# Hidden rows of a token tile: turned on TensorE, or in 32x32 blocks on VectorE with an exchange through memory

**Profiler page.** One profiled execution on the slowest core, in us unless ns is written; L12 is line 12 of the kernel. 1 busy time (PEld: TensorE's weight loads), 2 busy tenths in 40 slices (PEclk: granted clock), 3 DMA queues, 4 the chain that ended last, 5 costly groups with the idle time before them and its releaser, 6 DMA issues.

```text
span 800.4 us, 13696 instructions
## 1 busy us (share of the span) xinstructions
PE 791.0 (99%) x4500; PEld 679.4 (85%) x4500; DVE 440.8 (55%) x871; ACT 297.9 (37%) x640; POOL 228.6 (29%) x234
## 2 busy tenths in 40 slices
PE   9999999999999999999999999999999999999996
PEld 8999999988888888888888899988888888888885
DVE  7989535636554476534665378716235535564351
ACT  7988743121131211212121123435343533633430
POOL 5585998026000360004300000053811111111110
PEclk9999999999999999999999999999999999999999
DMA  8998860020000300002000021344444643764100
GB/s 247 303 315 275 318 266 1 1 92 1 1 0 1 106 0 1 1 0 93 1 1 0 1 111 49 112 143 163 158 159 149 235 157 137 257 218 173 57 15 26
DMA packets 42173, 86.88 MB, mean 109 GB/s; under 512 B 6462, under 2 KB 14910, under 8 KB 41600
## 3 DMA queue, kind: packets, MB, share of 16 engines
q1 hardware_dynamic: 35600, 75.41, 27.2%
q0 software_dynamic: 3360, 10.40, 3.7%
q10 hardware_dynamic: 3152, 0.26, 0.3%
HBM read 72.54 MB, written 14.30 MB: 109 GB/s over the span
## 4 chain that ended last, share of the span: by engine, by line
PE 96%; DMA 3%; issue 1%; SPq 0%; DVE 0%; POOL 0%; ACT 0%; POOLq 0%; ACTq 0%; DVEq 0%
PE ps L1194 28%; PE ps L1196 28%; PE ps L1195 28%; PE ps L1127 3%; PE ps L1348 2%; PE ps L1162 2%; DMA kt<-kT 2%; PE ps L1147 1%; PE ps L1266 1%; PE ps L1121 1%; DMA qraw<-qT 0%; DMA out<-osb,sidx 0%; PE ps L1376 0%; PE ps L1370 0%; POOL qbd L614 0%
## 5 line engine op out<-in xcount | busy, mean ns | idle before, releaser
L1194 PE MATMUL ps<-xn_hi,GV_hi 128*128 128x512 f32 (+1 forms) x384 | 144.7, 377 | 0.0
L1196 PE MATMUL ps<-xn_hi,GV_lo 128*128 128x512 f32 (+1 forms) x384 | 144.3, 376 | 0.0
L1195 PE MATMUL ps<-xn_lo,GV_hi 128*128 128x512 f32 (+1 forms) x384 | 144.2, 376 | 0.0
L1590 DVE TENSOR_TENSOR ps<-silu,ps 128x512 f32<-128x512 f32 (+1 forms) x60 | 38.7, 645 | 114.8 <-PE ps L1196 113.0
L1619 DVE CUSTOM_DVE_ANT_0 ps<-ysb,wrb 128x512 f32<-128x512 f32 x120 | 88.7, 740 | 15.4 <-ACT ysb L931 1.6
L920 ACT ACTIVATE silu<-ps 128x512 f32<-128x512 f32 (+1 forms) x60 | 33.3, 555 | 165.5 <-PE ps L1196 140.7
L926 ACT ACTIVATE h_hi<-ps 128x512 fp32r<-128x512 f32 (+1 forms) x60 | 33.4, 556 | 159.1 <-DVE ps L1590 159.1
L1196 PE MATMUL ps<-Wo_hi,h_lo 128*128 128x512 f32 x216 | 84.5, 391 | 0.0
L1195 PE MATMUL ps<-Wo_lo,h_hi 128*128 128x512 f32 x216 | 84.4, 391 | 0.0
L1194 PE MATMUL ps<-Wo_hi,h_hi 128*128 128x512 f32 x216 | 84.2, 390 | 0.0
L1194 PEld LDWEIGHTS ps<-xn_hi,GV_hi 128*128 128x128 f32 x384 | 72.1, 188 | 11.7
(11 more groups left out here) (201 smaller groups left out, 1502.7 us busy)
## 6 DMA issues: line engine op xcount, KB each, us to landing
EW_raw<-w SPq DMA_DIRECT2D x32, 1024.0 KB, 7.0
vt<-vW SPq DMA_DIRECT2D x16, 512.0 KB, 5.2
kt<-kT SPq DMA_DIRECT2D x47, 96.0 KB, 5.0
qraw<-qT SPq DMA_DIRECT2D x15, 288.0 KB, 5.6
xT_rows<-xo SPq DMA_DIRECT2D x12, 288.0 KB, 6.0
raw_out<-w_out SPq DMA_DIRECT2D x3, 1024.0 KB, 7.8
xraw<-xT_rows SPq DMA_DIRECT2D x3, 1024.0 KB, 7.1
y_rows<-ysb SPq DMA_DIRECT2D x3, 1024.0 KB, 4.9
```

Of the source, the lines that this page charges most:

```text
L1194: nc.tensor.matmul(out, a_hi, b_hi, start=start, stop=False)
L1195: nc.tensor.matmul(out, a_hi, b_lo, start=False, stop=False)
L1196: return nc.tensor.matmul(out, a_lo, b_hi, start=False, stop=stop)
L1590: nc.vector.tensor_tensor(hid, sil, hid, ALU.mult).then_inc(h_ready, 1)
```

**Timings so far.**

| | before |
|---|---|
| time, median of 3 runs | 801.7 us (801.65 to 802.3) |
| profiled execution, its time and its span | 802.21 us, 800.4 us |
| granted TensorE clock | 0.998 |
| chain that ended last: TensorE, DMA | 96%, 3% of the span |
| busy: TensorE, VectorE, ScalarE, GpSimd | 99%, 55%, 37%, 29% of the span |
| scatters of output tiles (`out<-osb,sidx`) | 21 |
| expert weights, 1024 KB each, issue to landing, median | 7.0 us |

**Task.**

```python
logits = x @ w_gate
expert_idx = np.argmax(logits, axis=1)
gate_w = probs[np.arange(N), expert_idx]        # of the softmax of logits
for e in range(E):                              # E = 8
    mask = expert_idx == e
    xe = x[mask]                                # rows of 512
    h = np.maximum(xe @ w1[e], 0.0)             # first product, rows of 1024
    ye = h @ w2[e]                              # second product, rows of 512
    out[mask] = gate_w[mask, None] * ye
```

**Modification.** The first product now runs two tiles ahead of the second. After tile 2, `hidden_T` and ScalarE's `relu` are gone. VectorE turns each 32x32 block of the hidden rows straight out of PSUM (`turn_hidden`); ScalarE's queue writes them to memory (`send_hidden`, two transfers) and reads them back with the blocks exchanged (`fetch_hidden`, four transfers); ScalarE takes relu of what landed into `h2T_hi` (`landed_hi`), and VectorE the low part in four pieces (`landed_lo`). The second products all use one PSUM bank; the gathered rows are one more tile ahead, with the gate copied out (`gate_of`) so that their buffer comes free earlier. The first tiles and the loops of ScalarE and VectorE are cut here.

```diff
--- before.py
+++ after.py
...
 ROUTE = 15
 RANKS_USED = 8
 QUARTERS = 4
+SQ = 32
+GROUPS = P // SQ
+SENT = HEAD + 1
+AHEAD = 3
...
+    h_blocks = nc.dram_tensor("h_blocks", [2, P, GROUPS, 2, P], F32, kind="Internal").ap()
     class Region:
...
+        h2raw = wr_.take("h2raw", GROUPS, 2, P)
         assert wr_.at <= dense_end
+        h_turned = hrow[:].rearrange("p (j g c) -> p j g c", j=2, g=GROUPS)
...
+        def sent(s):
+            return s - SENT + 1
+        def half_of_T(t, j):
+            return t[:, KD * j:KD * (j + 1), :].rearrange("p k (i t) -> p i k t", i=GROUPS)
...
             def gather(s, tokens=N):
                 if s >= DEEP:
-                    pool.wait_ge(osb_ready, done(s - DEEP + 1))
+                    pool.wait_ge(xs_free, s - DEEP + 1)
                 nc.gpsimd.indirect_dma_start(
                     out=xs[s % DEEP][:], out_offset=None, in_=y_rows[0:tokens, :],
                     in_offset=bass.IndirectOffsetOnAxis(ap=gidx[:, s:s + 1], axis=0)).then_inc(xs_in[s % DEEP], 16)
...
             used = used_tiles(pool)
...
                     act.wait_ge((o_half, o_psum)[j], done(s))
                     nc.scalar.activation(h2T_hi[:, KD * j:KD * (j + 1), :].rearrange("p k t -> p (k t)"),
                                          ps[:, HT_BANK + j, :], ACT.Copy).then_inc(h2T_hi_ready, 1)
+            def send_hidden(s, u):
+                for j in range(2):
+                    act.wait_ge(hrow_ready, done(2 * s + j + 1))
+                    act.dma_start(h_blocks[u, :, :, j, :], h_turned[:, j]).then_inc(h_out[j], 16)
+            def fetch_hidden(s, u):
+                for j in range(2):
+                    act.wait_ge(h_out[j], 16 * sent(s))
+                act.wait_ge(h2T_ready, done(2 * s))
+                for group in range(GROUPS):
+                    act.dma_start(h2raw[group * SQ:(group + 1) * SQ].rearrange("f i j c -> f i (j c)"),
+                                  h_blocks[u, :, group].rearrange("(i f) j c -> f i (j c)", i=GROUPS)).then_inc(h_in, 16)
+            def landed_hi(s):
+                act.wait_ge(h_in, 16 * GROUPS * sent(s))
+                for j in range(2):
+                    act.wait_ge((o_half, o_psum)[j], done(s))
+                    nc.scalar.activation(half_of_T(h2T_hi, j), h2raw[:, :, j, :].rearrange("p i (k t) -> p i k t", k=KD), ACT.Relu).then_inc(h2T_hi_ready, 1)
             def expert_at(s):
...
             round_part(1, 3)
             round_for(third, 0)
-            def slot_tile(s, u, left=2):
+            def slot_tile(s, u, left=AHEAD):
                 if left >= 1:
                     next_ = expert_at(s + 1)
+                if left >= 3:
+                    third_ = expert_at(s + 3)
+                landed_hi(s)
+                if left >= 3:
+                    round_for(third_, 0)
+                if left >= 1:
+                    fetch_hidden(s + 1, 1 - u)
+                    round_for(next_, 1)
+                if left >= 3:
+                    rows_hi(s + 3, 1 - u)
                 if left >= 2:
-                    after_next = expert_at(s + 2)
-                hidden_T_hi(s)
-                if left >= 2:
-                    round_for(after_next, 0)
-                if left >= 1:
-                    relu(s + 1)
-                if left >= 2:
-                    rows_hi(s + 2, u)
-                if left >= 1:
-                    round_for(next_, 1)
...
-            def slot_tile(s, v, loads, left=2, here=None):
-                if here is None:
-                    here = expert_of(s)
-                then = expert_of(s + 1) if left >= 1 else None
-                if left >= 1:
-                    first_product(s + 1, (v + 1) % 2, 0, then)
-                    hidden_T(s)
-                    first_product(s + 1, (v + 1) % 2, 1, then)
+            def slot_tile(s, here, left=AHEAD):
+                then = None
                 if left >= 2:
-                    rows_T(s + 2, (v + 2) % DEEP, loads)
-                bank = O2_BANK if left > 0 else LAST_O_BANK
-                second_product(s, here, slice(0, KF2 // 2), bank)
-                if left == 1:
-                    hidden_T(s + 1)
-                second_product(s, here, slice(KF2 // 2, KF2), bank)
+                    then = expert_of(s + 2)
+                    first_product(s + 2, s % 2, 0, then)
+                    first_product(s + 2, s % 2, 1, then)
+                second_product(s, here, slice(0, KF2 // 2))
+                if left >= 3:
+                    rows_T(s + 3, (s + 3) % DEEP, landed_rows(s + 3))
+                second_product(s, here, slice(KF2 // 2, KF2))
                 return then
+            def landed_rows(s):
+                return 16 * (s // DEEP) + 16
...
             first_product(2, 0, 0, e2)
             rows_T(3, 3, 16)
             first_product(2, 0, 1, e2)
-            def landed_rows(s):
-                return 16 * ((s + 2) // DEEP) + 16
-            then = e2
-            for s in range(HEAD, LEAST - 2):
-                then = slot_tile(s, s % DEEP, landed_rows(s), here=then)
-            def last_slots(s, here):
-                with pe.If(used == s + 2):
-                    slot_tile(s + 1, (s + 1) % DEEP, landed_rows(s + 1), 0, slot_tile(s, s % DEEP, landed_rows(s), 1, here))
-                if s + 2 < SLOTS:
-                    with pe.If(used > s + 2):
-                        last_slots(s + 1, slot_tile(s, s % DEEP, landed_rows(s), 2, here))
-            assert (LEAST - 2) % DEEP == 0
-            last_slots(LEAST - 2, then)
+            e3 = expert_of(HEAD + 1)
+            first_product(HEAD + 1, 1, 0, e3)
+            hidden_T(HEAD)
+            first_product(HEAD + 1, 1, 1, e3)
+            rows_T(HEAD + 2, (HEAD + 2) % DEEP, landed_rows(HEAD + 2))
+            second_product(HEAD, e2)
+            e4 = expert_of(HEAD + 2)
+            first_product(HEAD + 2, 0, 0, e4)
+            rows_T(HEAD + 3, (HEAD + 3) % DEEP, landed_rows(HEAD + 3))
+            first_product(HEAD + 2, 0, 1, e4)
+            here, next_ = e3, e4
+            for s in range(SENT, LEAST - AHEAD):
+                here, next_ = next_, slot_tile(s, here)
+            def last_slots(s, here, next_):
+                with pe.If(used == s + AHEAD):
+                    at = here, next_
+                    for left in reversed(range(AHEAD)):
+                        at = at[1], slot_tile(s + AHEAD - 1 - left, at[0], left)
+                if s + AHEAD < SLOTS:
+                    with pe.If(used > s + AHEAD):
+                        last_slots(s + 1, next_, slot_tile(s, here))
+            last_slots(LEAST - AHEAD, here, next_)
         @blk.vector
...
                 slots = slice(0, HEAD)
                 ids_of(slots, MISC, HEAD, head_ids)
-            def rows_lo(s, u, bank=X_BANK):
+            def rows_lo(s, u, bank=X_BANK, v4=None):
+                v4 = s if v4 is None else v4
                 dve.wait_ge(xsT_hi_ready, done(s + 1))
                 v.tensor_tensor(xsT_lo[u][:].rearrange("p k t -> p (k t)"), ps[:, bank, :],
                                 xsT_hi[u][:].rearrange("p k t -> p (k t)").bitcast(F32),
                                 ALU.subtract).then_inc(xsT_ready, 1)
+                v.tensor_copy(gate_of[:, v4:v4 + 1], xs[v4][:, D:D + 1]).then_inc(xs_free, 1)
             def chunk(c, first=False):
                 for f in range(KF):
...
                 dve.wait_ge(o_psum, done(s + 1))
                 if stored is not None:
                     dve.wait_ge(o_out[u], stored)
-                v.tensor_scalar(osb[u][:], ps[:, bank, :], xs[u][:, D:D + 1], None,
+                v.tensor_scalar(osb[u][:], ps[:, bank, :], gate_of[:, u:u + 1], None,
                                 ALU.mult).then_inc(osb_ready, 1)
             link(v.tensor_tensor(ended[:], start[:, 1:E + 1].unsqueeze(1).to_broadcast([P, SLOTS, E]),
...
                         v.tensor_tensor(half_of(EW_lo, i, e), half_of(EW_raw, i, e), half_of(EW_hi, i, e).bitcast(F32),
                                         ALU.subtract).then_inc(splits[which], 1)
-            def slot_tile(s, v4, stored, left=2):
+            def turn_hidden(s):
+                for j in range(2):
+                    dve.wait_ge(h_psum, done(2 * s + j + 1))
+                    if isinstance(s, int) and s == SENT:
+                        dve.wait_ge(hT_psum, done(2 * SENT))
+                    else:
+                        dve.wait_ge(h_out[j], 16 * sent(s - 1))
+                    v.transpose(h_turned[:, j].rearrange("p g (k t) -> p k g t", k=KD),
+                                ps[:, H_BANK + j, :].rearrange("p (k g f) -> p k g f", k=KD, g=GROUPS)).then_inc(hrow_ready, 1)
+            def landed_lo(s):
+                dve.wait_ge(h2T_hi_ready, done(2 * s + 2))
+                for i in range(GROUPS):
+                    tokens = slice(i * SQ, (i + 1) * SQ)
```

(112 more changed lines are left out.)

**Predicted.** The prediction took TensorE, 96% of the chain that ended last, to bound the stage. From 801.7 us it took 15.8 saved and added 4 and 5 of waits: 794.9, predicted as 795 us, range 788 to 804.

**Outcome.** The edit cost 4.3% of the run time.

The changed kernel takes 835.85 us (median of 4 runs, 833.17 to 838.49) against 801.67 us before: ratio 1.0428, 95% interval 1.0392 to 1.0463. It is 34 us slower, where 7 us less were forecast.

What follows compares the result with a forecast made beforehand.

Steps and rivals of the forecast that it cites:

- The saving, 0.88 us a tile and 15.8 us in all: TensorE's eight transposes and the slower first matmul behind them go from 18 of 21 token tiles: 0.88 us each, 15.8 us.
- The wait at the end, 5 us: Last two tiles, one buffer for turned hidden rows: each waits for a ScalarE copy and four low pieces, 2.5 us each.
- "I allow 4 us of waits": Where an expert begins, VectorE's weight pieces and 1 MB loads sharing the DMA with the exchange cost 4 us in all.
- The strongest way to a slower kernel: Exchange, two serial transfers per tile behind ScalarE's roundings, lands 1 us late on 18 tiles: 809 us; chance of slower 0.15.

**Why the prediction was wrong.**

The kernel is slower mainly because the exchange of the hidden rows shares the DMA with the expert weights: while 1 MB loads run, its transfers mostly land after 8 to 13 us instead of 2.5 to 3, and with the loads cut to one sixteenth the kernel took 811.5 us instead of 835.9, 24.3 us less. That is about half of the 50 us by which it missed the time without any wait (785.7 us, below). It takes both, loads and exchange: with full loads and the same lead, but the hidden rows still turned on TensorE and nothing exchanged, the kernel took 820.4 us. Without the 15.8 us of transposes that would be about 804.6 us, so beside full loads the exchange costs some 31 us.

- *The saving, 0.88 us a tile and 15.8 us in all: right.* The eight transposes of 18 tiles left, and with loads and weight work both cut a tile took 11.38 us instead of 12.27.
- *The wait at the end, 5 us: right in size.* TensorE waited 3.04 and 2.33 us between the last second products, where no first product is left to cover the copies of the hidden rows.
- *"I allow 4 us of waits" where experts begin: this step failed.* TensorE waited 31.1 us ahead of the end, 3.6 of them at the start of the exchange. Seven waits, 17.6 us, followed a late landing of the exchange. I named the loads as sharing the DMA, but kept short landings for the exchange; in fact a write or a read took up to 12 or 13 us beside the loads, and ScalarE, which issues them in order, could not read back, round or copy gathered rows meanwhile: it was idle for 16.9 us ahead of five roundings, each right behind the issue of four reads. The Trainium skill states the sharing (DMA: Bandwidth & Descriptors, section "Issuing engines are not separate DMA queues"): transfers issued by different engines run on the same 16 DMA engines and interleave. The traces agree: with the loads cut, no transfer of the exchange took over 5.7 us, with full loads up to 13.0.
- *What two tiles of lead do to the weight work: missing from the sum.* In tile s the first weights of tile s+3 and the second weights of tile s+1 are now prepared, instead of those of s+2 and s+1. An expert with two tiles so brings two experts' work into one tile: four roundings of 1.9 us and four subtractions of 2.29 us, 12.0 us in series up to the next first product. Three such tiles waited 2.9 us each. Cutting that work after the loads took off another 10.4 us, to 801.1 us. With the lead kept, but the turning left on TensorE and nothing exchanged, the kernel took 820.4 us: the lead, with the single PSUM bank that comes with it, costs 19 us by itself. It also sends the 1 MB loads in groups of four instead of two, so that they land later (median 9.1 us instead of 7.1) and are in flight for longer at a stretch (from 703.05 to 722.30 us in the changed kernel, from 703.45 to 713.02 before).
- *The start: missing.* ScalarE's copy of the gathered rows stands behind the second sending, and TensorE waited 3.0 us there once. Most of it comes with the lead: with nothing sent, and relu in that place, TensorE still waited 2.15 us.
- *The clock: missing.* Seven of the eleven waits over 2 us ended in, or were followed within 1 us by, a stretch at half the granted clock (0.50, so 1.2 GHz, as at 701.0 to 704.4 us); behind the other four it stayed at 1.00 up to the next wait. The lost clock, 13.5 us, is worth most of the saving. Waits, clock and saving together come to the measured time: 801.7 - 15.8 + 36.5 + 13.5 = 835.9, and to 2 us less than the one execution in which they were read.
- *The strongest way to a slower kernel, 1 us late in each of 18 tiles, 809 us: the right transfers, the wrong tiles.* In tiles without loads beside them the exchange is in time; beside loads it is later by several us, not by one.

Where the gain went is therefore three sums over what an undisturbed pipeline would give (801.45 - 15.8 = 785.7 us): 15.5 us stay when loads and weight work are both cut, waits at the two ends and the clock behind them; 10.4 us come with the weight work; 24.3 us with the loads. They hold for this order of cutting, loads first.

How those 24.3 us divide stays open. With the lead alone and the exchange's transfers issued but read by nobody the kernel took 833.2 us, 12.7 us more than without them, so issuing them in ScalarE's order and sharing the DMA cost something even where no product waits for what lands. Of the seven waits in the trace four, 10.5 us, are for the hidden rows themselves, and three, 7.1 us, for gathered rows that ScalarE copied late. Late weights have no part in them: every part had landed before ScalarE came to round it. No kernel here keeps full loads and lets only the hidden rows be in time.

**What to carry to other kernels.**

Cost a transfer that is put on the path of each tile beside the largest load that can run at the same time, not at its undisturbed landing, and count its two directions in series. Where a pipeline gets one stage deeper, list for each tile which periodic jobs and loads now fall into it together, and sum them on each engine in its order. A saving of under a microsecond a tile is soon lost to a few waits of 3 us, and clock lost behind them comes on top (here 15.8 us saved, 36.5 us of waits, 13.5 us of clock).

**What the runs showed of the hardware.**

- A 256 KB write or 128 KB read of the exchange landed, in the changed kernel, in 2.3 to 4.1 us with no weight load in flight and mostly in 8 to 13 us beside two to four 1 MB loads from another engine's queue. The loads themselves went from 7.1 to 11.5 us (median from 590 us on); with the lead alone, which sends them in fours, they took 9.1.
- Issuing is not free for the engine that does it: a read took ScalarE's queue 0.45 us (309/453/1327 ns) and a write 0.54 us, about 3 us for the six of a tile.
- A wait of 2.93 us was followed by 3.4 us at a granted clock of 0.50 in one place; behind a wait of 2.76 us the next eight microseconds stayed at 1.00. With the lead alone, waits of 1.90 and 1.87 us (at 628.0 and 720.1 us) were followed by 3.4 us at 0.50, and another of 1.90 us was not. In all, half-clock stretches cost 13.5 us beside 36.5 us of waits in the changed kernel.
- VectorE turns 128x512 out of PSUM in 32x32 blocks in 0.67 to 0.72 us, twice a tile, against 0.79 us for TensorE's eight transposes of 128x1024.
